# Attention beside a first MLP: blocks of 384, 512, 512, 512, 512, 384 and 256 tokens, tiles two places later, remainders last, fewer keys a level

### What is the reference?

```python
for t in range(S):                       # for each b, h; state is D x D
    y[:, :, t] = r_t @ (state + (u * k_t) outer v_t)
    state = w_t[:, None] * state + k_t outer v_t
x = y as (3072, 384)
h = x @ moe_w_in                         # 384 -> 2048
x = (h * clip(h + 3, 0, 6) / 6) @ moe_w_out      # 2048 -> 384
out = (x @ w_a) * (x @ w_b) @ w_out      # 384 -> 1536 -> 384
```

### Which lines change?

- The blocks of the first MLP become 384, 512, 512, 512, 512, 384, 256 (before: 384, 384, 512, 512, 512, 384, 384). Tiles 16 to 31 are now 512 wide and the last 16 tiles 256.
- Tile n goes to the place two later (`AHEAD`): the first two places of step 1 have no tile, and two tiles follow the last place of step 7.
- In the first tile of a block the matmuls with the remainder of x come last, and each waits for its own part of the split only.
- A level of span 2L has 64 - L keys instead of 64 (32 at the top, as before).
- The splits of blocks 1 and 2 move to the end of the block before; `split_lo(0)` moves into place 1 of step 1.
- Widths of a step are written as functions of the step; all steps keep 384 tokens. `carry` has two copies.

```diff
-BLOCKS1 = (384, 384, 512, 512, 512, 384, 384)
+BLOCKS1 = (384, 512, 512, 512, 512, 384, 256)
+AHEAD = 2
+STEPS = tuple((b, 384 * i, 384) for b in range(B) for i in range(2))
...
         def hi_after(t):
-            if t < 4:
-                return NF1 * t - 5
-            return NMIX + 2 if t == 4 else first_of(t - 1) + 6
+            if t <= 2:
+                return NF1 * t - 1
+            return NF1 * t - 5 if t <= NMIXB else max(first_of(t - 1) + 6, NMIX + 2)
 
         def lo_after(t):
-            return hi_after(t) + 1 if t < 4 else hi_after(t)
+            return hi_after(t) + 1 if 2 < t <= NMIXB else hi_after(t)
...
             for s in range(NSTEP):
                 for i in range(NPLACE):
-                    n = NPLACE * (s - 1) + i
+                    n = NPLACE * (s - 1) + i - AHEAD
                     yield s, i, n if n >= 0 else None
+            for i in range(AHEAD):
+                yield NSTEP, i, NMIX - AHEAD + i
...
-                            keys = HALF if slot == TOP else C
+                            keys = C - L
...
+                order = [(k, p) for k in range(KT) for p in range(len(PASSES))]
                 if f == 0:
-                    pe.wait_ge(s_xhi, KT * (t + 1))
-                    pe.wait_ge(s_xlo, KT * (t + 1))
+                    order.sort(key=lambda kp: (PASSES[kp[1]][1], kp))
...
-                    for k in range(KT):
-                        for p, (wp, xp) in enumerate(PASSES):
-                            last = nc.tensor.matmul(
+                    for k, p in order:
+                        wp, xp = PASSES[p]
+                        if f == 0 and half == 0:
+                            pe.wait_ge(s_xlo if xp else s_xhi, KT * t + k + 1)
+                        last = nc.tensor.matmul(
...
-                if i == 0:
-                    take_first(s, 0)
-                    if s == 1:
-                        split_lo(0)
-                    raise_level(s, 0, FIRST)
-                    take_first(s, 1)
-                    raise_level(s, 1, FIRST)
+                if s == NSTEP:
+                    pass
+                elif i == 0:
+                    for x in range(2):
+                        take_first(s, x)
+                        raise_level(s, x, FIRST)
                 elif i < TOP - 1:
                     for x in range(2):
                         take_scores(s, x, i)
                         raise_level(s, x, i)
+                        if s == 1 and i == 1 and x == 0:
+                            split_lo(0)
```

More of the change, by code:

```diff
@@ L21 @@
 NTAKEN = NSLOT - 2
-SEG = S // 2
-NCS = SEG // C
-NSTEP = 2 * B
+STEPS = tuple((b, 384 * i, 384) for b in range(B) for i in range(2))
+NSTEP = len(STEPS)
+MAXSEG = 384
 NPLACE = 8
-SUMS = (2 * NCS, 2 * NCS - 2)
+AHEAD = 2
 DM = H * D
@@ L46, with seg, width, ncs @@
 NMIX = NPLACE * (NSTEP - 1)
+NMIXB = NMIX // NF1
+def seg(s):
+    return STEPS[s][2]
+def width(s):
+    return 2 * seg(s)
+def ncs(s):
+    return seg(s) // C
+def nt(s):
+    return width(s) // P
+def token(s):
+    return S * STEPS[s][0] + STEPS[s][1]
+def begins(s):
+    return STEPS[s][1] == 0
+def ends(s):
+    return STEPS[s][1] + seg(s) == S
+def sums(s):
+    return 2 * (ncs(s) - (1 if ends(s) else 0))
 def t_base(L):
@@ L93, in build @@
                 A = [alloc(at, f"A{x}", [P, 2, NT, C]) for x in range(2)]
-                Y3 = alloc(at, "Y3", [P, SEG])
-                carry = [alloc(at, f"carry{x}", [P, 2, D]) for x in range(2)]
+                Y3 = alloc(at, "Y3", [P, MAXSEG])
+                carry = [alloc(at, f"carry{x}", [P, 2, 2, D]) for x in range(2)]
                 mask = alloc(at, "mask", [P, NL - 2, HALF], i32)
@@ L218, in sums_before @@
         def sums_before(s):
-            return sum(SUMS) * (s // 2) + SUMS[0] * (s % 2)
+            return sum(sums(i) for i in range(s))
         def places():
@@ L233, in y_out, with y_in @@
             if to is Y3:
-                return Y3[rows, :].rearrange("p (c g t) -> p g c t", g=2, t=C)[:, g]
-            out = X[rows, x:2 * x + 1, s * SEG:(s + 1) * SEG].rearrange("p a (c g t) -> p g a c t", g=2, t=C)[:, g]
+                return Y3[rows, 0:seg(s)].rearrange("p (c g t) -> p g c t", g=2, t=C)[:, g]
+            out = X[rows, x:2 * x + 1, token(s):token(s) + seg(s)].rearrange("p a (c g t) -> p g a c t", g=2, t=C)[:, g]
             return out if x else out[:, 0]
-        def y_in(x, rows, g, pairs):
-            n = NT // 2
+        def y_in(s, x, rows, g, pairs):
+            n = nt(s) // 2
             src = att_ps[x][rows, g, pairs[0] * n * C:(pairs[-1] + 1) * n * C]
@@ L248, in load_r @@
                 at, i = place_of(s, x), (2 * s + x) % 4
-                sp.dma_start(cols(slice(0, P), at, S), rkw_d[s, x, :, 0:S]).then_inc(s_rk[i], 16)
+                sp.dma_start(cols(slice(0, P), at, width(s)), rkw_d[s, x, :, 0:width(s)]).then_inc(s_rk[i], 16)
             def load_k(s, x):
                 at, i = place_of(s, x) + S, (2 * s + x) % 4
-                sp.dma_start(cols(slice(0, P), at, S), rkw_d[s, x, :, S:2 * S]).then_inc(s_rk[i], 16)
+                sp.dma_start(cols(slice(0, P), at, width(s)), rkw_d[s, x, :, S:S + width(s)]).then_inc(s_rk[i], 16)
             def load_w(s, x):
                 at, i = place_of(s, x) + 2 * S, (2 * s + x) % 4
-                sp.dma_start(cols(slice(0, P), at, S), rkw_d[s, x, :, 2 * S:3 * S]).then_inc(s_w[i], 16)
+                sp.dma_start(cols(slice(0, P), at, width(s)), rkw_d[s, x, :, 2 * S:2 * S + width(s)]).then_inc(s_w[i], 16)
             def load_v(s, x):
@@ L263, in load_v @@
                 sp.wait_ge(s_t[x], s + 1)
-                sp.dma_start(cols(slice(0, P), at, S), v_d[s, x]).then_inc(s_v[i], 16)
+                sp.dma_start(cols(slice(0, P), at, width(s)), v_d[s, x, :, 0:width(s)]).then_inc(s_v[i], 16)
             def load_slice(n):
@@ L273, in pack @@
                 for half in range(2):
-                    dst = X[64 * half + 48:64 * half + 64, :, s * SEG:(s + 1) * SEG]
-                    sp.dma_start(dst, Y3[64 * half:64 * half + 48, :]).then_inc(s_pack, 16)
+                    dst = X[64 * half + 48:64 * half + 64, :, token(s):token(s) + seg(s)]
+                    sp.dma_start(dst, Y3[64 * half:64 * half + 48, 0:seg(s)]).then_inc(s_pack, 16)
             def place_begins(s, i):
@@ L338, in decays @@
                 for i, L in enumerate(LEVELS):
-                    n = S // (2 * L)
+                    n = width(s) // (2 * L)
                     if i == 0:
@@ L344, in decays @@
                         pool.wait_ge(s_step[x], (NL - 1) * s + i)
-                    dst = cols(slice(0, P), decay_at(x) + t_base(2 * L), n) if i < NL - 1 else cols(slice(0, P), decay_at(x) + CHUNK_AT, 2 * NCS)
+                    dst = cols(slice(0, P), decay_at(x) + t_base(2 * L), n) if i < NL - 1 else cols(slice(0, P), decay_at(x) + CHUNK_AT, 2 * ncs(s))
                     ins = nc.gpsimd.tensor_tensor(dst, AP(rkwd, at, [[WID, P], [2, n]]),
@@ L371, in first @@
                     pe.wait_ge(s_yodd, 6 * (s - 1) + 4 + 2 * x)
-                for c in range(NT):
+                for c in range(nt(s)):
                     for h in range(2):
@@ L435, in chunks_in_front @@
                 pe.wait_ge(s_local, 2 * s + x + 1)
-                for m in (2, 1, 4, 3, 8, 5, 10, 7, 0, 9, 6, 11):
-                    a, n = divmod(m, NCS)
-                    if n == 0 and s % 2 == 0:
+                for m in (2, 1, 4, 3, 8, 5, 10, 7, 0, 9, 6, 11) if ncs(s) == 6 else (2, 1, 6, 3, 0, 5, 4, 7):
+                    a, n = divmod(m, ncs(s))
+                    if n == 0 and begins(s):
                         continue
                     for h in range(2):
-                        state = carry[x][head(h), a, :] if n == 0 else cols(head(h), r_at + S + m * D, D)
+                        state = carry[x][head(h), (s - 1) % 2, a, :] if n == 0 else cols(head(h), r_at + S + m * D, D)
                         last = nc.tensor.matmul(att_ps[x][head((h + m) % 2), m % 2, m // 2 * C:(m // 2 + 1) * C],
@@ L469, in hidden @@
                 for half, i in enumerate(hidden_banks(n)):
-                    for k in range(KT):
-                        for p, (wp, xp) in enumerate(PASSES):
-                            last = nc.tensor.matmul(
-                                h_ps[i][:, 0:w], weights(second, f, wp, half * DM + k * P),
-                                X_lo[:, k, STARTS[t]:STARTS[t] + w] if xp else XH[:, t % 2, k, 0:w],
-                                start=(p == 0 and k == 0), stop=(p == 2 and k == KT - 1))
+                    for k, p in order:
[3 more added lines that the diff above has]
+                        last = nc.tensor.matmul(
+                            h_ps[i][:, 0:w], weights(second, f, wp, half * DM + k * P),
+                            X_lo[:, k, STARTS[t]:STARTS[t] + w] if xp else XH[:, t % 2, k, 0:w],
+                            start=((k, p) == order[0]), stop=((k, p) == order[-1]))
```

(74 more changed lines are left out.)

### What does the profiler show before the change?

One profiled execution on the slowest core, in us unless ns is written; L12 is line 12 of the kernel. 1 busy time (PEld: TensorE's weight loads), 2 busy tenths in 40 slices (PEclk: granted clock), 3 DMA queues, 4 the chain that ended last, 5 costly groups with the idle time before them and its releaser, 6 DMA issues.

```text
span 1023.4 us, 24525 instructions
## 1 busy us (share of the span) xinstructions
PE 987.6 (97%) x10904; PEld 850.8 (83%) x10904; DVE 459.5 (45%) x795; ACT 360.3 (35%) x658; POOL 119.1 (12%) x129
## 2 busy tenths in 40 slices
PE   5699899999999999999999999999999999999998
PEld 4598789988888888888999988888888888888886
DVE  6687777768586754333335322223222222222222
ACT  1454544362534334333435422212222222221222
POOL 2344330202020102000003420000000000000000
PEclk9889899999999999999999999999999999999999
DMA  5462223222131110000004200000000000000000
GB/s 195 145 202 94 72 61 97 79 64 86 54 85 49 34 42 14 1 1 1 1 1 138 94 1 1 31 1 1 31 1 0 32 0 1 31 1 1 31 1 31
DMA packets 17544, 46.16 MB, mean 45 GB/s; under 512 B 2337, under 2 KB 3361, under 8 KB 17441
## 3 DMA queue, kind: packets, MB, share of 16 engines
q1 hardware_dynamic: 17152, 44.21, 13.7%
q10 hardware_dynamic: 288, 0.40, 0.1%
HBM read 38.70 MB, written 4.72 MB: 42 GB/s over the span
## 4 chain that ended last, share of the span: by engine, by line
PE 88%; DVE 6%; issue 2%; ACT 2%; DMA 1%; POOL 1%; SPq 0%; ACTq 0%; DVEq 0%; POOLq 0%
PE h_ps L472 48%; PE acc_ps L488 32%; PE att_ps L392 5%; DVE rkwd L579 2%; PE att_ps L402 1%; DVE rkwd L562 1%; PE att_ps L377 1%; ACT rkwd L671 1%; DVE X L589 1%; POOL rkwd L346 1%; PE att_ps L442 1%; DVE A L548 1%; PE att_ps L426 1%; DMA rkwd<-rkw_in 0%; PE att_ps L414 0%
## 5 line engine op out<-in xcount | busy, mean ns | idle before, releaser
L472 PE MATMUL h_ps<-XH,W_rest 128*128 128x512 f32 x720 | 231.3, 389 | 0.0
L488 PE MATMUL acc_ps<-G,W 128*128 128x384 f32 (+1 forms) x1008 | 218.7, 361 | 0.0
L472 PE MATMUL h_ps<-XH,W 128*128 128x384 f32 (+1 forms) x672 | 213.9, 373 | 4.1 <-DVE X_lo L595 4.1
L611 DVE TENSOR_TENSOR G<-act,G 128x512 fp32r<-128x512 f32 (+1 forms) x184 | 129.3, 703 | 169.0 <-ACT G L755 168.9
L488 PEld LDWEIGHTS acc_ps<-G,W 128*128 128x128 f32 x1008 | 182.3, 189 | 17.2
L755 ACT ACTIVATE G<-act 128x512 fp32r<-128x512 f32 (+1 forms) x184 | 109.4, 594 | 193.2 <-PE acc_ps L488 92.0
L606 DVE TENSOR_TENSOR act<-act,h_ps 128x512 f32<-128x512 f32 x72 | 49.5, 688 | 282.1 <-ACT act L744 282.1
L472 PEld LDWEIGHTS h_ps<-XH,W_rest 128*128 128x128 f32 x720 | 135.1, 188 | 28.0
L472 PEld LDWEIGHTS h_ps<-XH,W 128*128 128x128 f32 x672 | 126.8, 191 | 18.2 <-issue 4.3
L744 ACT ACTIVATE act<-h_ps 128x512 f32<-128x512 f32 x72 | 43.1, 598 | 278.0 <-PE h_ps L472 278.0
L472 PE MATMUL h_ps<-X_lo,W_rest 128*128 128x512 f32 x360 | 140.0, 389 | 0.0
(11 more groups left out here) (51 smaller groups left out, 646.2 us busy)
## 6 DMA issues: line engine op xcount, KB each, us to landing
rkwd<-rkw_in SPq DMA_DIRECT2D x47, 384.0 KB, 3.1
rkwd<-v_in SPq DMA_DIRECT2D x16, 384.0 KB, 3.1
W_raw<-w_in SPq DMA_DIRECT2D x16, 384.0 KB, 4.5
W_rest_raw<-w_in SPq DMA_DIRECT2D x10, 576.0 KB, 3.8
out<-X SPq DMA_DIRECT2D x18, 256.0 KB, 2.2
X<-Y SPq DMA_DIRECT2D x16, 72.0 KB, 2.6
W_first_raw<-w_in SPq DMA_DIRECT2D x2, 576.0 KB, 4.4
rkwd<-rkw_in ACTq DMA_DIRECT2D x1, 384.0 KB, 4.9
```

Of the source, the lines that this page charges most:

```text
L472: last = nc.tensor.matmul(h_ps[i][:, 0:w], weights(second, f, wp, half * DM + k * P), X_lo[:, k, STARTS[t]:STARTS[t] + w] if xp else XH[:, ...
L488: last = nc.tensor.matmul(acc_ps[:, k, 0:w], weights(second, f, wp, at + k * P), G[buffer(n)][:, gp, 0:w], start=(f == 0 and p == 0), stop ...
L611: nc.vector.tensor_tensor(g[:, 1, 0:w], act_sb[buffer(n)][:, 0:w], g[:, 0, 0:w].bitcast(fp32), ALU.subtract).then_inc(s_glo, 1)
```

### What were the times without the change?

| | before |
|---|---|
| median of 3 runs | 1024.84 us (1023.57 to 1025.66) |
| profiled execution: its own time | 1025.27 us |
| profiled execution: span | 1023.4 us |
| TensorE busy (matmul) | 987.6 us, 97% |
| TensorE weight loads | 850.8 us, 83% |
| VectorE busy | 459.5 us, 45% |
| ScalarE busy | 360.3 us, 35% |
| GpSimd busy | 119.1 us, 12% |

### What did the forecast say?

TensorE was taken to bound the kernel almost everywhere; 8.0 (widening) - 11.5 (last block) - 0.7 (shift) - 3 (keys) - 2 (remainders, splits) = -9.2 us, or 1015 us, range 1007 to 1022.

### Faster or slower?

Run time stayed within half a per cent, up by 0.36%.

| | before | after |
|---|---|---|
| median | 1024.84 us (1023.57 to 1025.66, 7 runs) | 1028.29 us (1027.05 to 1030.11, 7 runs) |
| ratio to before | | 1.0036, 95% interval 1.0022 to 1.0049 |
| profiled execution: its own time, span | 1025.27, 1023.4 us | 1030.11, 1028.2 us |

A forecast was written before the change was run, and what follows sets the result against it.

The forecast's parts named there:

- the shift by two places: Step 1's first two places lose their tiles, two tiles run alone at the end: net -0.7 us.
- the new blocks: First MLP: widening tiles 16 to 31 to 512 columns costs 8.0 us, narrowing the last block to 256 saves 11.5.
- the order of the remainders and the places of the splits: Near block starts: remainders last and splits off the narrow tiles save idle time and slow clock, -2 us.
- The keys: Score matmuls of attention: four levels drop 30 keys in all, 3.8 us in eight steps, not all showing: -3 us.
- the 8.8 us saved: Step 1's first two places: 17.8 us with a tile each, estimated 9 us without tiles.
- the two tiles at 8.1 us: After the attention: two tiles alone at the end cost 2 x 18 x 225 ns = 8.1 us.
- 5.28 and 5.78 us a place: Tiles of 384 columns beside attention steps 3 and 4, of 512 beside 5 and 6; widening costs about 8.0 us.
- the 135 ns of the forecast: Last block, running alone: a matmul of 256 columns takes 135 ns, against 175 ns for 384.
- 11.5 forecast: Last block at 256 columns: 288 matmuls save 11.5 us.
- the 0.48 us a step: Score matmuls: 30 fewer keys over four levels save 0.48 us a step pro rata.
- the forecast's strongest rival: Weight load sets 175 ns, so 256 columns, keys and block starts gain nothing: 1032 us; chance of slower 0.10.

### Why was the prediction wrong?

1015 us was forecast and 1028.3 us measured, a gain of 9 us turned into a loss of 3.7. **The main cause is that two terms were mis-sized: the shift by two places costs 4.1 us alone where -0.7 was forecast, and the new blocks cost about 2.3 us where -3.5 was forecast.** A third, -2 us for the order of the remainders and the places of the splits, for which the forecast had no row, came to nothing. The keys, 2.4 us faster alone where 3 were forecast, don't make up for this.

**The shift: two tiles were moved out of places where they cost nothing.** The forecast set step 1's first two places at 17.8 us with tiles and 9 us without, and the two tiles at 8.1 us when they run alone at the end. The end was right: that stretch grew by 8.2 us with the shift alone. The failing step is the 8.8 us saved: step 1 gave back 0.9 us with the shift alone and 0.4 in the whole change. The two bare places do get short, 10.4 us, but what runs there isn't bound by TensorE: the multiplications of the decays on GpSimd, the multiplications by them and the split on VectorE. That chain goes on, and the third place pays. Timeline of the kernel after, all engines:

```profile
47.50 7.39 POOL L389 TENSOR_TENSOR rkwd<-rkwd 128x384 f32<-128x384 f32 x12
...
51.08 1.49 DVE L608 TENSOR_TENSOR rkwd<-rkwd 128x768 f32<-128x768 f32 x1 [1.78 <-POOL rkwd L389]
...
52.50 2.02 DVE L641 TENSOR_TENSOR X_lo<-X,XH 128x384 fp32r<-128x384 f32 x3
...
52.72 1.42 PE L435 MATMUL att_ps<-rkwd 48*60 48x32 f32 x48 [2.73 <-DVE rkwd L608]
...
57.62 1.42 PE L435 MATMUL att_ps<-rkwd 48*60 48x32 f32 x48 [3.47 <-DVE rkwd L608]
```

The first three places of step 1 took 22.63 us before and 19.87 after:

```profile
41.11:63.74 22.63, 17.53 (x334) 16.19 (x334) 16.88 (x21) 8.82 (x16) 12.26 (x16) 0.70 0.39 125
```

```profile
42.28:62.15 19.87, 11.87 (x303) 10.87 (x302) 16.54 (x17) 5.54 (x10) 12.90 (x15) 0.50 0.41 131
```

TensorE's busy time falls from 17.5 to 11.9 us, VectorE's hardly moves, and TensorE, which now waits 7.2 us for VectorE's multiplications, is granted half its clock (1.2 GHz) for the whole stretch. By the end of the step 0.4 us is left of the saving, less than the 0.7 us by which step 1 differs between two traces with the same work in it. Putting 36 matmuls back into the two bare places left the kernel's time within its interval (a ratio to before of 1.0043 with them, 1.0036 without) and step 1 no longer (50.6 us against 51.7), though these also kept the clock higher (a mean of 0.90 against 0.81). The tiles themselves show the same: with the shift undone, step 1 took 50.8 us with its two tiles and 51.1 without them beside the old blocks, 51.2 and 51.7 beside the new. So TensorE's share of these two places is free, while two tiles of 512 columns alone at the end cost 8.2 us.

**The blocks: the stages before were cut at the wrong times.** The forecast had 5.28 and 5.78 us a place beside 384 and 512 columns, 8.0 us for sixteen tiles. Its stage borders, 141, 225.5 and 318 us, came from adding up the matmul counts of short windows, which count an instruction at a border in both; the error grew from stage to stage, and the two windows held 2004 and 1912 matmuls where two pairs of steps hold 2025 each. The steps' own first matmuls stand at 144.65, 230.87 and 329.12 us, which gives 86.2 and 98.25 us, a difference of 12.0 us, and the widened tiles cost 12.3 us against the same kernel with the old blocks. Beside attention the widened tiles cost 12.3/16 = 0.77 us each, near the 0.96 us that they cost alone (4.08 - 3.12 us a tile): TensorE is all but filled there, and little hides: its idle time in steps 3 to 5 falls from 3.4 to 0.9 us.

**The last block: the matmuls were faster than assumed, the block was not.** A tile of 256 columns goes in 2.16 us at best, 120 ns a matmul, not the 135 ns of the forecast; sixteen would save 15.4 us. The block saved 8.4 us and what follows it 1.4, 9.8 in all, against 11.5 forecast. In this block's matmuls TensorE waits 4.1 us for VectorE's remainders, which are held up while GpSimd makes the second MLP's weights; the block of 384 had none of these waits, though some of its remainders were held up too, by up to 1.7 us. TensorE's wait, by who waited, for whom, us in total, times and the longest:

```profile
PE acc_ps L534 <- DVE G L657: 4.1, 6, 1.4
```

With the slow restart after each wait, the tiles are late by about 5.4 us, counted between the starts of their `project`, which is nearly all of the 5.6 us missing (15.4 - 9.8). No run moved GpSimd's work away, so this is read from traces; the two other traces with this block have the same 4.1 us. Timeline of the kernel after, GpSimd and then VectorE:

```profile
555.74 2.69 POOL L395 TENSOR_TENSOR W_rest<-W_rest_raw,W_rest 128x1152 fp32r<-128x1152 f32 x1 [135.69 <-ACT W_rest L761]
562.44 5.48 POOL L395 TENSOR_TENSOR W_rest<-W_rest_raw,W_rest 128x1152 fp32r<-128x1152 f32 x2 [4.00 <-ACT W_rest L761]
```

```profile
549.24 0.42 DVE L649 SCALAR_TENSOR_TENSOR act<-act,h_ps 128x256 f32<-128x256 f32 x1 [0.59 <-ACT act L789]
...
551.40 0.42 DVE L649 SCALAR_TENSOR_TENSOR act<-act,h_ps 128x256 f32<-128x256 f32 x1 [0.65 <-ACT act L789]
...
554.64 0.43 DVE L657 TENSOR_TENSOR G<-act,G 128x256 fp32r<-128x256 f32 x1 [0.66 <-ACT G L802]
556.06 0.42 DVE L649 SCALAR_TENSOR_TENSOR act<-act,h_ps 128x256 f32<-128x256 f32 x1 [0.99 <-ACT act L789]
556.97 1.75 DVE L657 TENSOR_TENSOR G<-act,G 128x256 fp32r<-128x256 f32 x1 [0.49 <-ACT G L802]
...
565.31 0.41 DVE L649 SCALAR_TENSOR_TENSOR act<-act,h_ps 128x256 f32<-128x256 f32 x1
566.20 2.00 DVE L657 TENSOR_TENSOR G<-act,G 128x256 fp32r<-128x256 f32 x1 [0.48 <-ACT G L802]
```

The first two lines of VectorE are one tile apart, 2.16 us. The remainder (L657, both inputs in SBUF) takes 0.43 us alone and 1.75 or 2.00 us when a GpSimd instruction is under way, and ends 0.28 us after one of those does; the gate (L649, one input in PSUM) stays at 0.41 us at the same time. The Trainium skill says this in "SBUF — State Buffer", section Who interferes with whom: a VectorE instruction with two SBUF inputs contends with a GpSimd instruction that reads SBUF, for a port pair that one of them holds for its whole instruction. The trace agrees, with the 0.43 us against 1.75 and 2.00.

**What held.** The keys were forecast at -3 us and gave -2.4 us alone (ratio 0.9977, 0.9968 to 0.9986); the 0.48 us a step was right in steps 5 to 7 (0.50 to 0.56). That 256 columns gain time, and don't stay at the pace of 384 as the forecast's strongest rival had it, was right too.

**The sum.** Keys -2.4 and shift +4.1 make +1.7 us; the changed kernel with the old blocks came out at +1.4, so that the order of the remainders and the places of the splits, forecast at -2 us, brought about nothing there. The new blocks add the rest, +2.3. That last term is a difference of two runs against the kernel before, good to about 1.7 us; the traces say 12.3 - 9.8 = +2.5 us. The parts don't simply add up, though, and the 4.1 us are not to be had by taking the shift out of the finished change. With the old blocks and no shift the kernel came out at +0.9 us where the keys alone give -2.4, so that the moved splits and the order cost about 3.3 us there. With the new blocks and no shift tile 16 waits 2.1 us for the split of its tokens and the kernel takes 1029.8 us. In the trace of the shift alone the stages that it touches give +2.1 of the 4.1 us and step 0 another 1.3. Why step 0 is longer in some traces stays open: it ended between 40.1 and 42.4 us in the eight of them, at 40.1 and at 42.4 in two that have the shift, and at 41.1 and 42.4 in two with the same mean clock of 0.95.

### What carries over to other kernels?

Before tiles are moved out of a stage, ask which engine sets that stage: here another engine's chain did, TensorE's work in it was free, and it came back at full price where TensorE is alone. Cut a trace's stages at the program's own events and compare the instruction counts of stages that should hold equal work; two windows with 2004 and 1912 matmuls are not two equal stages. A narrower tile brings its ScalarE and VectorE chain, and what GpSimd blocks in it, nearer to TensorE's time.

### What did the runs show of the hardware?

Alone and at full clock, a tile's 18 matmuls with a new weight load each went in 4.08, 3.12 and 2.16 us for 512, 384 and 256 columns: 226.7, 173.3 and 120.0 ns a matmul, a straight line of 53.3 ns per 128 columns with 13.3 ns over. The weight load of 128 by 128 sets no floor down to 256 columns. The same matmuls of two tiles in a row, for 512 columns (kernel after) and 384 (before); the gates above show 256:

```profile
384.76 0.39 PE L518 MATMUL h_ps<-XH,W 128*128 128x512 f32 x1
...
388.84 0.39 PE L518 MATMUL h_ps<-XH,W 128*128 128x512 f32 x1
```

```profile
526.78 1.72 PE L488 MATMUL acc_ps<-G,W 128*128 128x384 f32 x9
529.90 1.72 PE L488 MATMUL acc_ps<-G,W 128*128 128x384 f32 x9
```

For 48-row float32 score matmuls of 32 columns in groups of four the time falls with the number of stationary columns, by 12 to 20 ns a column: 96 of them took 1.52, 1.44, 1.28 and 1.09 us for 60, 56, 48 and 32.
